# Attention operands in 64-row halves by heads, with each product's results in a pair of banks

**Trace summary.** The page is one execution under the profiler, slowest core; times in us unless marked ns, Lnnn a source line. Parts: engine busy times, 40 slices in busy tenths (PEclk is TensorE's granted clock), DMA queues, the critical chain, the costliest instruction groups (busy, mean ns, idle before and its releaser), DMA issues.

```text
span 500.9 us, 8708 instructions
## 1 busy us (share of the span) xinstructions
PE 472.5 (94%) x3491; PEld 392.8 (78%) x3494; DVE 231.6 (46%) x440; ACT 179.6 (36%) x370; POOL 60.1 (12%) x88
## 2 busy tenths in 40 slices
PE   5977879889998999999999999999999999999996
PEld 2766779787887888888888888888888888888884
DVE  6587575776646445454555555222232222322222
ACT  4453543544416132234544455222131212222221
POOL 1456331442201111000000000000000000000000
PEclk8778899999999999999999999999999999999999
DMA  8543422441220130000232310000010000100001
GB/s 168 178 144 109 135 72 72 136 125 54 64 54 15 57 100 1 1 1 4 80 110 89 97 69 2 0 0 2 0 54 0 1 0 0 54 0 1 0 2 52
DMA packets 13572, 26.37 MB, mean 53 GB/s; under 512 B 1964, under 2 KB 6892, under 8 KB 13532
## 3 DMA queue, kind: packets, MB, share of 16 engines
q1 hardware_dynamic: 13084, 25.66, 17.3%
q10 hardware_dynamic: 448, 0.15, 0.2%
HBM read 23.84 MB, written 1.97 MB: 52 GB/s over the span
## 4 chain that ended last, share of the span: by engine, by line
PE 81%; DVE 3%; ACT 3%; issue 2%; POOL 1%; ACTq 0%; POOLq 0%; DVEq 0%
PE bank L991 49%; PE bank L1039 6%; PE bank L1040 6%; PE bank L1041 6%; PE bank L1047 3%; PE bank L1048 3%; PE bank L940 2%; PE bank L960 2%; PE bank L953 2%; PE bank L970 1%; PE bank L979 1%; DVE gv_split L752 0%; ACT hid_hi L520 0%; DVE hid L785 0%; DVE y L721 0%
## 5 line engine op out<-in xcount | busy, mean ns | idle before, releaser
L991 PE MATMUL bank<-x_hi,gv_split 128*128 128x512 f32 (+1 forms) x790 | 243.3, 376 | 3.6 <-DVE hid L776 2.4
L991 PE MATMUL bank<-x_lo,gv_split 128*128 128x512 f32 (+1 forms) x474 | 175.4, 373 | 0.0
L991 PEld LDWEIGHTS bank<-x_hi,gv_split 128*128 128x128 f32 x790 | 146.2, 190 | 31.0 <-issue 2.3
L520 ACT ACTIVATE hid_hi<-hid 128x512 fp32r<-128x512 f32 (+1 forms) x79 | 47.0, 595 | 155.6 <-DVE hid L789 90.5
L991 PEld LDWEIGHTS bank<-x_lo,gv_split 128*128 128x128 f32 x474 | 90.3, 190 | 15.6
L789 DVE TENSOR_TENSOR hid<-hid,bank 128x512 f32<-128x512 f32 x48 | 33.0, 687 | 134.4 <-PE bank L991 134.4
L513 ACT ACTIVATE hid<-bank 128x512 f32<-128x512 f32 (+1 forms) x79 | 44.0, 556 | 115.1 <-PE bank L991 115.1
L796 DVE TENSOR_TENSOR hid_lo<-hid,hid_hi 128x512 fp32r<-128x512 f32 (+1 forms) x79 | 50.9, 644 | 43.7 <-ACT hid_hi L520 43.4
L1039 PE MATMUL bank<-hid_hi,wo_split 128*128 128x512 f32 (+1 forms) x158 | 60.4, 383 | 0.3 <-DVE hid_lo L796 0.3
L1041 PE MATMUL bank<-hid_hi,wo_split 128*128 128x512 f32 (+1 forms) x158 | 59.3, 375 | 0.0
L1040 PE MATMUL bank<-hid_lo,wo_split 128*128 128x512 f32 (+1 forms) x158 | 59.3, 375 | 0.0
(11 more groups left out here) (107 smaller groups left out, 392.8 us busy)
## 6 DMA issues: line engine op xcount, KB each, us to landing
gv_raw<-wgv SPq DMA_DIRECT2D x24, 384.0 KB, 3.1
kv_sb<-kv SPq DMA_DIRECT2D x24, 164.0 KB, 3.9
wo_raw<-wo SPq DMA_DIRECT2D x24, 160.0 KB, 3.0
qk_sb<-qk SPq DMA_DIRECT2D x22, 160.0 KB
gate<-og SPq DMA_DIRECT2D x12, 160.0 KB, 2.7
outT<-y_out SPq DMA_DIRECT2D x6, 256.0 KB, 2.0
qk_sb<-qk SPq DMA_DIRECT2D x2, 256.0 KB
outT<-y_tail SPq DMA_DIRECT2D x3, 128.0 KB, 2.2
```

Of the source, the lines that this page charges most:

```text
L520: nc.scalar.activation(hid_hi[j][:, 0:size], hid[j][:, 0:size], ACT.Copy).then_inc(hi_done, 1)
L991: mm = pe.matmul(ps[:, 0:size], lhsT, moving, start=(i == 0), stop=(i == len(passes) - 1))
```

**Old kernel.**

| | before |
|---|---|
| time, median of three | 505.04 us |
| time of the profiled execution, and its span | 503.05 us, 500.9 us |
| TensorE busy, whole span | 472.5 us (94%) |
| TensorE busy in 0 to 20, 20 to 40, 40 to 50 us | 13.69, 16.37, 6.35 us |
| TensorE busy in 50 to 75, 75 to 100 us | 20.30, 22.98 us |
| TensorE busy in 100 to 150, 150 to 200, 200 to 245 us | 47.59, 48.68, 45.00 us |
| VectorE, ScalarE, GpSimd busy | 231.6, 179.6, 60.1 us |
| granted TensorE clock in 0 to 20, 20 to 40, 40 to 50, 50 to 75, then on | 0.74, 0.83, 0.85, 0.93, 1.00 |

**Computes.**

```python
def _attn_ref(q, k, v, i_gate, f_gate, o_gate):      # B, H, S, D = 2, 8, 768, 40
    for t in range(S):
        m_new = np.maximum(f_gate[:, :, t] + m, i_gate[:, :, t])
        f_stab = np.exp(f_gate[:, :, t] + m - m_new)
        i_stab = np.exp(i_gate[:, :, t] - m_new)
        m = m_new
        C = f_stab[:, :, None, None] * C + i_stab[:, :, None, None] * np.einsum('bhd,bhe->bhde', vt, kt)
        n = f_stab[:, :, None] * n + i_stab[:, :, None] * kt
        h_tilde = np.einsum('bhde,bhe->bhd', C, qt)
        nq = np.einsum('bhd,bhd->bh', n, qt)[:, :, None]
        y[:, :, t] = sigmoid(o_gate[:, :, t]) * h_tilde / np.maximum(np.abs(nq), 1.0)

def _moe_ref(x, w_gate, w_val, w_out, rms_g):        # 1536 tokens, 320 -> 1536 -> 320
    xn = x / np.sqrt(np.mean(x * x, axis=-1, keepdims=True) + 1e-06) * rms_g
    g = xn @ w_gate
    return g * sigmoid(g) * (xn @ w_val) @ w_out

def _moe2_ref(x, w_gate, w_val, w_out):
    return sigmoid(x @ w_gate) * (x @ w_val) @ w_out

# reference: y -> tokens x 320 -> _moe_ref -> _moe2_ref
```

**Change tried.** The zeros and the memsets that wrote them are gone. q and k of a chunk stand in two blocks of 64 rows: heads 0 to 3 in the block of their own batch, heads 4 to 7 in the block of the other. v and the weighted k stand in the 64 rows of their batch. Scores, past products and state sums go round four quarters of the array (two row blocks by two column blocks), and the heads of each half write a bank of their own in a pair. The own product has its two batches in different rows and different columns, in one bank.

The banks are given out anew: scores, past products and state sums in a pair, and exponents, own products and turned results in bank 5. Scores now follow the exponents directly, ahead of the value products. The waits follow the banks. The third exponential of the gates moves one unit earlier.

```diff
-            qk = [sba(f"qk_sb{i}", [P, 3, H, L]) for i in range(2)]
-            kv = [sba(f"kv_sb{i}", [P, 2 * H * DV + DM]) for i in range(2)]
+            qk = [sba(f"qk_sb{i}", [QR, 2, H, L]) for i in range(2)]
+            kv = [sba(f"kv_sb{i}", [P, H * DV + DM]) for i in range(2)]
...
+        own_rows = lambda b: slice(L * b, L * b + L)
+        row_block = lambda b, h: b if h < H // 2 else 1 - b
+        state_rows = lambda b, h: slice(L * row_block(b, h), L * row_block(b, h) + D)
+        k_of = lambda c, b, h: qk[c % 2][state_rows(b, h), 0, h]
+        q_of = lambda c, b, h: qk[c % 2][state_rows(b, h), 1, h]
+        v_of = lambda c, b, h: kv[c % 2][own_rows(b), DV * h:DV * h + DV]
+        QUARTERS = [(b, h) for first in range(H // 2) for h in (first, first + H // 2) for b in range(B)]
...
-        s_ps = lambda c: bank[2 + c] if c < READY else bank[5]
-        own_ps = lambda c: bank[4] if c == 1 else bank[6]
-        past_ps = bank[7]
-        st_ps = bank[5]
-        xt_ps = lambda c: bank[c] if c < READY else bank[7]
+        own_ps = lambda c: bank[4] if c == 1 else bank[5]
+        xt_ps = lambda c: bank[c] if c < READY else bank[5]
+        s_ps = lambda c: pair_heads(late_pair if c else early_pair, 0, L)
+        past_ps = pair_heads(late_pair, 0, DV)
+        st_ps = lambda c: pair_heads(late_pair if c >= READY else early_pair, SUMS, DV)
...
         def load_qk(eng, c):
-            n = L if c < 2 else D
             need(eng, att_out, c - 1)
-            eng.dma_start(qk[c % 2][0:n, 0:2], qk1[c, 0, 0:n]).then_inc(qk_in[c % 2], 16)
-            eng.dma_start(qk[c % 2][L:QR, 1:3], qk1[c, 1, 0:D]).then_inc(qk_in[c % 2], 16)
+            for r in range(2):
+                eng.dma_start(qk[c % 2][L * r:L * r + D], qk1[c, r]).then_inc(qk_in[c % 2], 16)
...
-            nc.vector.memset(qk[0][L:P, 0], 0.0).then_inc(zeroed, 1)
...
             def exponents(c):
                 if c >= READY:
-                    pe.wait_ge(p_done, c)
-                    pe.wait_ge(state_done, c)
+                    pe.wait_ge(comb_done, c - 1 if c == READY else c)
+                    pe.wait_ge(cols_done, part_of(c) + 1 if c > READY + 1 else READY)
+                    need(pe, xlo_done, c if READY < c and c - 1 not in TURNED_LATE else 0)
...
             def scores(c):
                 if c >= READY:
-                    pe.wait_ge(exp_done, c + 1)
-                for h in range(H):
-                    for b in range(B):
-                        mm = pe.matmul(s_ps(c)[L * b:L * b + L, L * h:L * h + L], k_of(c)[:, h], q_of(c, b)[:, h],
-                                       start=True, stop=True)
+                    pe.wait_ge(comb_done, c)
+                    need(pe, state_done, c if c > READY else 0)
+                for b, h in QUARTERS:
+                    mm = pe.matmul(s_ps(c)[own_rows(b), h // HH, h % HH], k_of(c, b, h), q_of(c, b, h),
+                                   start=True, stop=True)
...
             def outputs(c):
+                if c - 1 in TURNED_LATE:
+                    pe.wait_ge(xlo_done, c)
                 for h in range(H):
                     for b in range(B):
-                        mm = pe.matmul(own_ps(c)[L * b:L * b + L, DV * h:DV * h + DV], prob[c % 2][:, h],
-                                       v_of(c, b)[:, h], start=True, stop=True)
+                        mm = pe.matmul(own_ps(c)[own_rows(b), DV * h:DV * h + DV], prob[c % 2][own_rows(b), h],
+                                       v_of(c, b, h), start=True, stop=True)
                 if c > 0:
-                    for h in range(H):
-                        for b in range(B):
-                            mm = pe.matmul(past_ps[L * b:L * b + L, DV * h:DV * h + DV], q_of(c, b)[:, h],
-                                           state[:, h], start=True, stop=True)
+                    for b, h in QUARTERS:
+                        mm = pe.matmul(past_ps[own_rows(b), h // HH, h % HH], q_of(c, b, h),
+                                       state[state_rows(b, h), h], start=True, stop=True)
...
             def state_sums(c):
-                for h in range(H):
-                    for b in range(B):
-                        mm = pe.matmul(st_ps[L * b:L * b + D, DV * h:DV * h + DV], kw[:, h], v_of(c, b)[:, h],
-                                       start=True, stop=True)
+                for b, h in QUARTERS:
+                    mm = pe.matmul(st_ps(c)[state_rows(b, h), h // HH, h % HH], kw[own_rows(b), h], v_of(c, b, h),
+                                   start=True, stop=True)
...
                 if u in SCORES_AT:
                     exponents(SCORES_AT[u])
+                    scores(SCORES_AT[u])
                 if u in OUTPUTS_AT:
                     outputs(OUTPUTS_AT[u])
                     if OUTPUTS_AT[u] < CH - 1:
                         state_sums(OUTPUTS_AT[u])
                 value_products(u)
-                if u in SCORES_AT:
-                    scores(SCORES_AT[u])
```

More of the change, by code:

```diff
@@ L54 @@
 TURNS_AT = {u + 2: c for u, c in SCORES_AT.items()}
+TURNED_LATE = [c for u, c in TURNS_AT.items() if u in SCORES_AT]
 PREP_AT = dict(zip([0, 1, 2, 3, 4, 8, 10, 12, 14, 15], range(2, NF)))
@@ L66 @@
 WARM_START, WARM_ROWS, WARM_SLOT, WARM_TURN = 12, 2, 2, 6
-TURNED_BEFORE = {1: 2, 2: 4}
+TURNED_BEFORE = {1: 1, 2: 4}
 def part_of(c):
@@ L103, in sem @@
             return ctx.enter_context(nc.semaphore(name))
-        bank = [ctx.enter_context(nc.psum_tensor(f"bank{i}", [P, 512], F32)) for i in range(8)]
+        ps = lambda name, n: ctx.enter_context(nc.psum_tensor(name, [P, n, 512], F32))
+        front, early_pair, middle, late_pair = ps("front", 2), ps("early_pair", 2), ps("middle", 2), ps("late_pair", 2)
+        bank = [x[:, j] for x in (front, early_pair, middle, late_pair) for j in range(2)]
         x_hi = sb("x_hi", [P, 3, B * S], F32R)
@@ L168, in build @@
         y_out = [sb(f"y_out{m}", [P, TB]) for m in range(2)]
[L170 to L175, removed]
+        own_rows = lambda b: slice(L * b, L * b + L)
[4 more added lines that the diff above has]
+        v_of = lambda c, b, h: kv[c % 2][own_rows(b), DV * h:DV * h + DV]
+        kt_of = lambda c: kv[c % 2][:, H * DV:].rearrange("p (h d) -> p h d", h=H)
+        QUARTERS = [(b, h) for first in range(H // 2) for h in (first, first + H // 2) for b in range(B)]
         g_ps, v_ps, y_ps = bank[0], bank[1], bank[2:5]
         arg_ps = lambda c: bank[c] if c < READY else bank[5]
-        s_ps = lambda c: bank[2 + c] if c < READY else bank[5]
-        own_ps = lambda c: bank[4] if c == 1 else bank[6]
-        past_ps = bank[7]
-        st_ps = bank[5]
-        xt_ps = lambda c: bank[c] if c < READY else bank[7]
+        own_ps = lambda c: bank[4] if c == 1 else bank[5]
+        xt_ps = lambda c: bank[c] if c < READY else bank[5]
         COLS = H * DV
-        cols_ps = lambda p: bank[6][:, COLS:] if p else bank[7][:, COLS:]
+        cols_ps = lambda p: bank[5][:, COLS:] if p else bank[4][:, COLS:]
         heads = lambda ps: ps[:, 0:H * DV].rearrange("p (h d) -> p h d", h=H)
+        HH = H // 2
+        SUMS = HH * L
+        pair_heads = lambda ps, at, n: ps[:, :, at:at + HH * n].rearrange("p j (h d) -> p j h d", h=HH)
+        halves = lambda x: x.rearrange("p (j h) d -> p j h d", j=2)
+        s_ps = lambda c: pair_heads(late_pair if c else early_pair, 0, L)
+        past_ps = pair_heads(late_pair, 0, DV)
+        st_ps = lambda c: pair_heads(late_pair if c >= READY else early_pair, SUMS, DV)
         gates_in, consts_in, eye_in, masks_in, gains_in = (
@@ L197, in build @@
         y_stored = sem("y_stored")
-        gain_done, setup_pool, zeroed, y_pad = (
-            sem(n) for n in ("gain_done", "setup_pool", "zeroed", "y_pad"))
+        gain_done, setup_pool, y_pad = (sem(n) for n in ("gain_done", "setup_pool", "y_pad"))
         m_done, kl_own, kl_done, log_done, a_own, a_done, log_hi_done, log_lo_done, a_hi_done, a_lo_done = (
@@ L240, in load_kv @@
             need(eng, st_done, min(c - 1, CH - 1))
-            eng.dma_start(kv[c % 2][0:L, 0:K_AT + DM], kv1[c, 0]).then_inc(kv_in[c % 2], 16)
-            eng.dma_start(kv[c % 2][L:P, K_AT:], kv1[c, 1]).then_inc(kv_in[c % 2], 16)
+            eng.dma_start(kv[c % 2][:], kv1[c]).then_inc(kv_in[c % 2], 16)
         def load_gate(eng, c):
@@ L340, in weigh_k @@
                 pool.wait_ge(exp_done, c + 1)
-                pool.wait_ge(kv_in[c % 2], 32 * (c // 2 + 1))
+                pool.wait_ge(kv_in[c % 2], 16 * (c // 2 + 1))
                 need(pool, st_done, c)
@@ L590, in _ @@
                     round_a(2)
-                if u == 4:
-                    gate_exponentials(2)
                 if u in TURNS_AT:
@@ L596, in _ @@
                     sum_squares(OUTPUTS_AT[u])
+                if u == 3:
+                    gate_exponentials(2)
                 if u in ENDS:
@@ L691, in weigh_scores @@
                 need(dve, att_out, c - 1)
```

(60 more changed lines are left out.)

**After the run.** The edit saved 2.4% of the run time.

The kernel takes 493.19 us after the change (median of four runs, 490.59 to 494.09) against 505.01 us before (median of four). The ratio is 0.9759, with a 95% interval of 0.9727 to 0.979. The profiled execution took 490.59 us, with a span of 488.8 us.

What follows compares the result with a forecast made beforehand. The prediction took TensorE to bound the kernel from about 75 us on. Its terms, 505 - 8 (products) - 4 (exponential wait) + 1 (new waits) - 3 (start), gave 491 us; it predicted 492 us, 486 to 500 in 8 of 10 cases.

Steps and rivals of the forecast that it cites:

- TensorE sets the time from 75 us on: From about 75 us: TensorE is the limit, busy 47.59 of 50 us between 100 and 150; product time saved comes off the end.
- Quarters halve three products: Scores, past and state products on four 64x64 quarters: each takes about half, 1.35 us a chunk, counted 1.0; 8 us in eight chunks.
- The weight load as the limit: Own, past and state matmuls: 30, 29 and 23 ns each with equal columns streamed, so loading stationary columns looks like the limit.
- The own product does not double: Own product stays on two tiles; slower case: halves sharing one bank take turns, 0.96 us in ten chunks, 508.6 us.
- The wait for the exponential, 4 us: Scores moved ahead of the value products no longer wait for the exponential: 4.0 us saved.
- new waits: Own product waits for the low half of x in the shared bank: about 0.4 us in three chunks, 1 us lost.
- The start, 3 us: First 75 us: 2 us for memsets gone and a load smaller by three eighths, 1 us for shorter products.

**Why the prediction was right, and where its terms were off.**

The forecast was 492 us. Its sum, 505 minus 8 for the products, minus 4 for a wait, plus 1 for a new wait, minus 3 at the start, gives 491; the microsecond between has no term. Measured were 493.19 us.

**Main cause.** Scores, past products and state sums now have all four 64x64 quarters of the array at work at once. With the change a chunk's four products cost 2.47 us on TensorE, before 3.70 us. When every head was kept in its own batch's rows, so that only the two diagonal quarters were used, with everything else of the change in place, they cost 3.70 us again and the kernel took 503.92 us, against 505.05 us for the kernel before (median of the runs beside it) and 493.19 us with the whole change. In the stretch from the exponent product of chunk 4 to that of chunk 11, where TensorE is the limit, that one step is worth 122.17 - 114.66 = 7.5 us of the 10.0 us won there: 1.23 us in each of seven chunks, 8.6 us, less 1.0 us more of waiting (4.0 against 3.0 us), because TensorE comes sooner to the work of VectorE and ScalarE. The whole kernel shows 10.7 us between the two, but 4.25 us of the difference between the two traces lie ahead of chunk 4, where the granted clock also differs (0.70 against 1.00 in 60 to 75 us); how much of those the quarters themselves make no run shows.

**TensorE sets the time from 75 us on: right.** It is busy 48.20 of 50 us between 100 and 150 us and all of 150 to 200 us, and what the products give up there arrives at the end: chunk 11 starts 11.18 us earlier and the span is 12.1 us shorter.

**Quarters halve three products: right, and a little larger than counted.** The forecast had 1.35 us a chunk if everything halved (with scores at 1.15 us, their busy time; from start to start they took 1.08) and counted 1.0 us; measured were 1.23 us. Scores went from 1.08 to 0.62 us, past products from 0.93 to about 0.45 us, state sums from 0.73 to about 0.47 us. The last chunk has no state sums and saves 0.93 us, so the eight chunks give 9.5 us where the forecast had 8. The same 32 matmuls in another order, two quarters in turns, cost 3.01 or 3.21 us a chunk, and the kernel 496.6 or 500.55 us. The Trainium skill, "TensorEngine Tiling (Array Packing)", Key Properties, has tiles that load and multiply in parallel; the traces agree where neighbours in the queue go to all four.

**The weight load as the limit: not tested.** The forecast read it from 23 ns a matmul with 40 stationary columns against 29 and 30 with 64. No run varied the columns alone, so the reason for the old rate stays open; only that bringing in the other pair of quarters lifts it is shown.

**The own product does not double: right.** The strongest way to the other side was that its two row halves, now in one bank, take turns, with 508.6 us. With only the diagonal in use it took 0.95 us, before 0.96 us. The Trainium skill, "TensorEngine Tiling (Array Packing)", Restrictions and Gotchas, says that different row tiles cannot access the same PSUM bank simultaneously; no cost of that kind shows here, in a product whose halves write different partitions of the bank.

**The wait for the exponential, 4 us: gone, but worth less.** With the scores put back behind the value products and waiting again, the stretch grew by 2.0 us and the kernel took 494.03 us, not clearly more than 493.19. The forecast charged 1 us for new waits. In the stretch they came to 0.8 us for the low half of x, as counted, and 1.5 us more for ScalarE's scaled rows ahead of the turn (3.2 against 1.7 us): TensorE got there sooner than the data did. That second wait was not in the sum. The two terms, 3 us net in the forecast, are 1.7 us by the waits and 2.0 us by putting the scores back.

**The start, 3 us: only 1.2 us reached the main part.** The forecast had 2 us for memsets gone and a shorter load, and 1 us for shorter products. The load shrinks less than the three eighths it counted: the two transfers that bring q and k of chunk 1 carry 416 KB before and 320 KB after, and the wait for them fell from 3.73 to 2.95 us. The first gate product came 3.31 us earlier, but the exponents of chunk 4 only 1.17 us. The traces show where most of the rest went. After, chunk 3's own product waits for the low half of x, because its bank now also holds the turned rows (start us, us, what):

```profile
48.73 0.55 PE L987 MATMUL middle<-ident,xn 128*128 128x128 f32 x3 [4.39 <-ACT xn L480]
...
54.12 1.83 PE L961 MATMUL middle<-kv_sb,prob 64*64 64x42 f32 x30 [3.23 <-DVE x_lo L754]
...
57.40 0.58 PE L999 MATMUL front<-x_hi,gv_split 128*128 128x256 f32 x1
```

In the kernel before, the own product (line 953) ran ahead of that wait, which fell on the past product alone:

```profile
54.49 1.13 PE L953 MATMUL bank<-kv_sb,prob 128*64 128x42 f32 x32
57.73 1.13 PE L960 MATMUL bank<-state,qk_sb 104*64 104x42 f32 x32 [2.11 <-DVE x_lo L741]
58.66 0.83 PE L970 MATMUL bank<-kv_sb,kw 128*40 128x42 f32 x32
59.42 0.39 PE L991 MATMUL bank<-x_hi,gv_split 128*128 128x256 f32 x1
```

The wait ended 3.6 us earlier after the change (54.12 against 57.73), the group only 2.0 us earlier (57.40 against 59.42). TensorE had waited 4.39 and 3.23 us, and the granted clock was 0.50, the lower of its two levels (1.2 GHz), in every 2 us from 50 to 58 us (0.53 over 50 to 60 us, 0.81 before): the own product's records span 1.83 us there and 1.07 us at full clock. From the end of the wait the group took 3.28 us, where the later chunks take 1.85 us at full clock and the kernel before, with only the past product and the state sums left to do, took 1.69 us. So of the 1.6 us lost here the own product behind the wait costs 0.16 us directly, and the lower clock 1.43 us. All the traces with the shared bank have this wait (2.8 to 3.4 us) and a granted clock of 0.50 to 0.67 in 50 to 60 us. Whether the clock stays down because the own product no longer runs during the wait is not shown: no run gave it a bank of its own again. The other 0.85 us between there and chunk 4 is not traced. The forecast had put this new wait at 0.4 us in three chunks; two of them show 0.39 us, and this one 3.23 us. The memsets, put back on tiles not yet in use, moved the exponents of chunk 4 by 1.13 us and the median not at all (492.3 us).

So the mechanism was right, and the total was closer than its terms: the products gave 9.5 us in place of 8, the waits about 2 in place of 3 net, the start 1.2 in place of 3. That the errors point in opposite directions and cancel is luck.

**What to carry to other kernels.**

Small matmuls that fill a quarter of the array gained here by how many quarters the queue kept at work: all four in turn saved 1.23 us a chunk, two in turn and then the other two 0.69 or 0.49 us, and two quarters of one diagonal alone nothing. Halving the operands by itself left the rate where two half-width tiles had it. Arrange the data so that all four are reachable (here half of the heads changed rows), check the rate from start to start, and keep the order free to change. A wait removed from an engine that then arrives sooner at the next wait is worth the difference (here 4.0 us removed, about 2 kept). A bank shared with a later stage can put a whole product behind a wait that earlier only hit a part; look at what the granted clock does there as well as at the wait.

**What the runs showed of the hardware.**

- Two quarters on one diagonal with 40 or 64 rows took the same as two half-width tiles with 104 or 128 rows, to 0.01 us a product: 1.08, 0.95, 0.94 and 0.73 us a chunk. The zeros cost TensorE nothing here.
- Order alone moved the scores, past product and state sums of a chunk, together with the unchanged own product, between 2.47 us (four in turn), 3.01 us (a diagonal, then the other) and 3.21 us (two quarters of one column block, then of the other; for the state sums, of one row block). With one diagonal only it is 3.70 us.
- With four quarters, matmuls of the next product start before the last ones of the product ahead: a past matmul at 117.58 us, the last own ones at 117.62 us. With one diagonal alone the three products stand strictly one behind the other in the trace. In a slice of 0.1 us in the middle of the past product the trace has 22 matmuls under way with four quarters, and 11 in the kernel before.
